# First feed-forward tile in two token halves, round 1 key scores multiplied early

## The diff under test

Tile 0 of the first feed-forward becomes 32 slices of 256 tokens (16 for the first step's tokens, then 16 for the second's), with a lag of 3 between hidden product and projection. The plan starts it after the first step of round 0, and merges the second step (now with its own `chain_end`) into the first 24 pieces of work and round 1 into the rest. The key scores 2 and 3 (of round 1) are multiplied before round 0's product, into four banks of their own, and VectorE transposes them from PSUM. The low parts of w_out are made slice by slice between the other work of GpSimd. The low part of the second step's result is stored and loaded from SyncE's queue instead of ScalarE's.

```diff
         four = ctx.enter_context(nc.psum_tensor("att", [P, 4, 512], F32))
         att = [four[:, i, :] for i in range(3)]
-        hid = [four[:, 3, :], ctx.enter_context(nc.psum_tensor("hid", [P, 512], F32))[:, :]]
-        acc = [ctx.enter_context(nc.psum_tensor(f"acc{i}", [P, 512], F32)) for i in range(3)]
+        next_four = ctx.enter_context(nc.psum_tensor("acc", [P, 4, 512], F32))
+        hid = [four[:, 3, :], next_four[:, 0, :]]
+        acc = [next_four[:, 1 + i, :] for i in range(3)]
...
+        HALF_T = TT_ // 2
+        N0 = 2 * NF
+
+        def step0(t):
+            return NF * (t + 1) if t else 0
+
+        def tile_of(i):
+            return max(i // NF - 1, 0)
+
+        def cols_of(i):
+            return slice(HALF_T * (i // NF), HALF_T * (i // NF + 1)) if i < N0 else slice(0, TT_)
+
+        def in_bank(bank, i):
+            return bank[:, 0:HALF_T] if i < N0 else bank[:, :]
+
+        def slot(buf, i):
+            return buf[:, i % 4 // 2, HALF_T * (i % 2):HALF_T * (i % 2 + 1)] if i < N0 else buf[:, i % 2, :]
+
+        def users(i):
+            return max(i - 3, 0) if i < N0 else i - 1
+
+        def at_once(i):
+            return i < N0 or i % NF < 2
...
-            return [("X", 0), ("lo", 0), ("lo", 1), ("lo", 2), ("T", 0), ("mask", 0), ("K", 2), ("V", 0), ("K", 3), ("Y", 0),
-                    ("S", 0), ("Q", 1), ("R", 1), ("V", 1), ("root", 1), ("Y", 1), ("norm", 1), ("S", 1)]
+            return [("X", 0), ("lo", 0), ("lo", 1), ("lo", 2), ("T", 0), ("V", 0), ("root", 1), ("Y", 0), ("S", 0)]
+
+        def chain_end():
+            return [("Q", 1), ("R", 1), ("V", 1), ("Y", 1), ("S", 1)]
 
         def feed(t):
-            out = []
-            for f in range(NF + 2):
-                out += [("H", NF * t + f)] if f < NF else []
-                out += [("P", NF * t + f - 2)] if f >= 2 else []
+            out, n, lag = [], NF if t else N0, 2 if t else 3
+            for f in range(n + lag):
+                out += [("H", step0(t) + f)] if f < n else []
+                out += [("P", step0(t) + f - lag)] if f >= lag else []
             return out
...
-        plan = [("K", 0), ("K", 1), ("root", 0), ("norm", 0), ("Q", 0)] + chain(0) + [("x", 0)]
+        EARLY, SWITCH = 6, 24
+        plan = [("K", 0), ("K", 1), ("root", 0), ("norm", 0), ("K", 2), ("Q", 0), ("K", 3)] + chain(0)
+        plan += [("part", f) for f in range(EARLY)] + [("x", 0)]
         for t in range(NR):
             steps = feed(t)
-            if t + 1 < NR:
-                begin, end = (10, 27) if t == 0 else (2, 27)
-                steps = merged(steps, chain(t + 1), begin, end) + [("x", t + 1)]
+            if t == 0:
+                first, rest = steps[:SWITCH], steps[SWITCH:]
+                steps = merged(first, chain_end(), 2, 20) + merged(rest, chain(1), 0, len(rest) - 4) + [("x", 1)]
+                for f in range(EARLY, NF):
+                    steps.insert(steps.index(("H", f - EARLY)) + 1, ("part", f))
+            elif t + 1 < NR:
+                steps = merged(steps, chain(t + 1), 2, 27) + [("x", t + 1)]
...
             def kb_load(s):
-                if s <= 2:
+                if s == 2:
                     sp.wait_ge(kq_p, 4 * s)
...
-                if r == 0:
-                    src = four[rows, :, :].rearrange("p b (n i) -> p i b n", i=CK)[:, cols]
+                if r < 2:
+                    src = (four, next_four)[r][rows, :, :].rearrange("p b (n i) -> p i b n", i=CK)[:, cols]
...
             def project(i):
-                t, f = i // NF, i % NF
-                if t == 0 and f % QF == 0:
-                    pe.wait_ge(w_lo_set, W_PARTS * (KM + f // QF + 1))
+                t, f, tok = tile_of(i), i % NF, cols_of(i)
+                if i < NF:
+                    pe.wait_ge(w_lo_set, W_PARTS * KM + f + 1)
...
-                    last = split_product(acc[m][:, :], w_out_hi[:, f, cols], w_out_lo[:, f, cols],
-                                         act_hi[:, i % 2, :], act_lo[:, i % 2, :], f == 0, f == NF - 1)
+                    last = split_product(acc[m][:, tok], w_out_hi[:, f, cols], w_out_lo[:, f, cols],
+                                         slot(act_hi, i), slot(act_lo, i), f == 0, f == NF - 1)
```

More of the change, by code:

```diff
@@ L140, in build @@
         st_y0_lo = [sem("st_first_y_lo_g0"), sem("st_first_y_lo_g1")]
-        ld_x0, ld_x = sem("ld_x0"), [sem(f"ld_x_{k}") for k in range(KM)]
+        ld_x0, ld_x = [sem("ld_x0_first"), sem("ld_x0_second")], [sem(f"ld_x_{k}") for k in range(KM)]
         h_p, relu_set, g_set, gh_set, gl_set = sem("h_p"), sem("relu_set"), sem("g_set"), sem("gh_set"), sem("gl_set")
@@ L163, in build, with two_on @@
         NS = NJ * NR
+        HALF_T = TT_ // 2
[14 more added lines that the diff above has]
+            return i < N0 or i % NF < 2
+        def two_on(i):
+            return i >= N0 and i % NF + 2 < NF
         def chain(r):
@@ L213, in build @@
             plan += steps + [("result", t)]
-        KA = [("K", 0)] + [w for w in plan if w[0] in "KQ" and w[1] >= 2]
+        KA = [("K", 0)] + [w for w in plan if w[0] in "KQ" and w[1] >= 2 and w != ("K", 3)]
         KA_AT = {w: n for n, w in enumerate(KA)}
-        BANKS, BEFORE = {}, {}
-        ring = [w for w in plan if w[0] in ON_PE and w not in (("K", 0), ("K", 1), ("Q", 0), ("K", 2), ("K", 3), ("S", 0), ("S", 1))]
-        for i, w in enumerate(ring):
[L227 to L232, removed]
+        BANKS, BEFORE, last_in = {}, {}, {}
+        BANKS["K", 0], BANKS["K", 1] = (0, 1), (2, 3)
+        BANKS["K", 2], BANKS["K", 3] = (4, 5), (6, 7)
+        for point in ("X", "T", "V", "Y"):
+            BANKS[point, 0] = (0, 1)
+        BANKS["Q", 0] = BANKS["S", 0] = (2, 3)
+        ring = [w for w in plan if w[0] in ON_PE and w not in BANKS]
+        for i, w in enumerate(ring):
+            BANKS[w] = (2 * i % 3, (2 * i + 1) % 3)
+        for w in [w for w in plan if w[0] in ON_PE]:
+            BEFORE[w] = tuple(last_in.get(b) for b in BANKS[w])
+            for half, b in enumerate(BANKS[w]):
+                last_in[b] = (w, half)
+            BANKS[w] = tuple((att + [hid[0], hid[1]] + acc)[b] for b in BANKS[w])
         def inverse_work(r):
@@ L250, in vector_order @@
             us = {"K": 1.2, "X": 2.4, "T": 2.4, "Q": 1.8, "R": 1.2, "V": 1.2, "S": 1.6, "Y": 2.4, "H": 2.05, "P": 2.05}
-            on_ve = {"norm": 2.2, "mask": 1.3, "X": 1.2, "T": 1.2, "Q": 1.4, "R": 1.1, "S": 1.1, "Y": 1.4, "weights2": 2.3, "split": 1.8}
-            out, todo, pe, ve = [], [], 4.0, 4.0
+            on_ve = {"norm": 2.2, "X": 1.2, "T": 1.2, "Q": 1.4, "R": 1.1, "S": 1.1, "Y": 1.4, "weights2": 2.3, "split": 1.8}
+            out, todo, pe, ve, opening = [], [], 4.0, 4.0, True
             free = {}
@@ L278, in vector_order @@
                         pe = max(pe, ve)
-                    pe += 2.5 if w == ("X", 0) else us[what] * (2 if i < 2 and what not in "HP" else 1)
+                    scale = 0.5 if what in "HP" and i < N0 else 2 if opening and what in "TVYSQ" else 1
+                    pe += 2.5 if w == ("X", 0) else us[what] * scale
+                if w == ("x", 0):
+                    pe, opening = max(pe, 66.0), False
                 if what == "root":
                     flush(i, ("gather", 2))
-                    todo += [("norm", i, 0, 2.2)] * (i > 1) + inverse_work(i)
-                    free["norm" if i > 1 else "inv", i, 0] = max(pe, ve) + 1.0
+                    todo += [("norm", i, 0, 2.2)] * (i > 0) + inverse_work(i)
+                    free["norm" if i > 0 else "inv", i, 0] = max(pe, ve) + 1.0
                 elif what == "K" and i % 2 == 1:
@@ L290, in vector_order @@
                     ve = max(ve, pe) + on_ve[what]
-                    if w not in (("R", 0), ("Q", 0)):
+                    if w not in (("R", 0), ("Q", 0), ("T", 0)):
                         out.append((what, i, 0))
@@ L360, in y_store @@
                 for g in range(NG):
-                    for src, dst, done in ((y_hi, yh_v, yh_set), (y_lo, yl_v, yl_set))[:1 if s < 2 else 2]:
+                    for src, dst, done, first in ((y_hi, yh_v, yh_set, st_y0_hi), (y_lo, yl_v, yl_set, st_y0_lo))[:2 if s else 1]:
                         sp.wait_ge(done, 2 * s + g + 1)
@@ L366, in y_store @@
                                          src[rows, g].bitcast(F32).rearrange("d (n b) t -> d n (b t)", b=NB)
-                                         ).then_inc(st_y if s > 1 else st_y0_hi[g], 16)
+                                         ).then_inc(st_y if s > 1 else first[g], 16)
             def x_first(j):
@@ L372, in x_first @@
                     cols = slice(P * (NG * j + g), P * (NG * j + g + 1))
-                    sp.dma_start(x_hi[:, :, cols].bitcast(F32), xh_v[:, :, cols]).then_inc(ld_x0, 16)
+                    sp.dma_start(x_hi[:, :, cols].bitcast(F32), xh_v[:, :, cols]).then_inc(ld_x0[j], 16)
+                    if j:
+                        sp.wait_ge(st_y0_lo[g], N_ST // 4 * (j + 1))
```

(149 more changed lines are left out.)

9 lines of the change are left out of this document (1 added, 8 removed).

## The computation

```python
# attention, q, k, v: (4, 8, 768, 48), beta: (4, 8, 768)
k_n = k / (np.linalg.norm(k, axis=-1, keepdims=True) + 1e-06)
for t in range(768):
    y[:, :, t] = np.einsum('bhd,bhde->bhe', q[:, :, t], state)
    v_old = np.einsum('bhde,bhd->bhe', state, k_n[:, :, t])
    state = state + beta_t * np.einsum('bhd,bhe->bhde', k_n[:, :, t], v[:, :, t] - v_old)
x = y as (3072, 384)
x = np.maximum(x @ w_in, 0.0) ** 2 @ w_out                    # w_in (384, 2048), w_out (2048, 384)
out = np.maximum(np.maximum(x @ w1, x @ w2), x @ w3) @ w_out2  # w1..w3 (384, 768), w_out2 (768, 384)
```

## Where the time went without the edit

| | before |
|---|---|
| median of 3 runs | 914.99 us (914.33 to 916.83) |
| the profiled execution | 914.14 us, span 912.3 us |
| TensorE busy | 850.7 us (93%) |
| VectorE busy | 433.9 us (48%) |
| ScalarE busy | 318.2 us (35%) |
| GpSimd busy | 181.7 us (20%) |
| first feed-forward matmul starts at | 86.62 us |

### One profiled run, no edit

The page is one execution under the profiler, slowest core; times in us unless marked ns, Lnnn a source line. Parts: engine busy times, 40 slices in busy tenths (PEclk is TensorE's granted clock), DMA queues, the critical chain, the costliest instruction groups (busy, mean ns, idle before and its releaser), DMA issues.

```text
span 912.3 us, 22377 instructions
## 1 busy us (share of the span) xinstructions
PE 850.7 (93%) x9952; PEld 711.5 (78%) x9952; DVE 433.9 (48%) x604; ACT 318.2 (35%) x522; POOL 181.7 (20%) x143
## 2 busy tenths in 40 slices
PE   4375999999999999999999999999999999999997
PEld 4364877787778777877778787888888888888886
DVE  6967979917951797169611112213232232323222
ACT  3321543354336433543354346642121211212111
POOL 1293322132223122313232314320000000000000
PEclk7566999999999999999999999999999999999999
DMA  9446015512451345134513146011020202010001
GB/s 295 144 113 179 17 55 144 172 48 85 115 157 37 90 121 156 37 91 121 152 42 82 34 131 250 1 47 58 1 70 1 70 1 70 0 36 1 15 21 35
DMA packets 51664, 75.11 MB, mean 82 GB/s; under 512 B 5616, under 2 KB 33136, under 8 KB 51184
## 3 DMA queue, kind: packets, MB, share of 16 engines
q1 hardware_dynamic: 48064, 71.82, 26.6%
q10 hardware_dynamic: 3504, 1.87, 0.8%
HBM read 54.79 MB, written 18.87 MB: 81 GB/s over the span
## 4 chain that ended last, share of the span: by engine, by line
PE 85%; DVE 6%; DMA 3%; issue 2%; ACT 1%; POOL 1%; SPq 1%; POOLq 0%; ACTq 0%; DVEq 0%
PE att L978 46%; PE acc L978 26%; PE hid L978 12%; DVE gb L722 2%; DMA x_lo<-x_lo_scratch 1%; POOL act_lo L489 1%; DMA w_raw<-in_w 1%; DMA x_lo_scratch<-y_lo 1%; DVE bv L882 1%; ACT act_hi L510 0%; DVE gb L720 0%; ACT am L510 0%; DVE rw L819 0%; DVE rw L830 0%; DVE rw L824 0%
## 5 line engine op out<-in xcount | busy, mean ns | idle before, releaser
L489 POOL TENSOR_TENSOR act_lo<-act,act_hi 128x512 fp32r<-128x512 f32 x96 | 131.4, 1370 | 385.3 <-ACT act_hi L510 378.8
L510 ACT ACTIVATE act_hi<-act 128x512 fp32r<-128x512 f32 x132 | 83.3, 631 | 247.5 <-DVE act L963 143.7
L963 DVE TENSOR_TENSOR act<-att,act 128x512 f32<-128x512 f32 x72 | 49.8, 692 | 186.5 <-PE att L978 186.5
L978 PE MATMUL acc<-act_hi,w_out_hi 128*128 128x512 f32 x288 | 117.2, 407 | 1.5 <-POOL act_lo L489 0.9
L978 PE MATMUL acc<-act_lo,w_out_hi 128*128 128x512 f32 x288 | 112.5, 391 | 0.0
L978 PE MATMUL acc<-act_hi,w_out_lo 128*128 128x512 f32 x288 | 112.4, 390 | 0.0
L978 PE MATMUL att<-x_hi,w_in_hi 128*128 128x512 f32 x144 | 58.9, 409 | 8.8 <-DMA x_lo<-x_lo_scratch 8.8
L978 PEld LDWEIGHTS acc<-act_hi,w_out_hi 128*128 128x128 f32 x288 | 54.0, 188 | 16.7 <-POOL act_lo L489 4.5
L978 PE MATMUL att<-w_in_hi,w_lo 128*128 128x512 f32 x162 | 63.4, 391 | 0.0
L978 PE MATMUL att<-x_hi,w_lo 128*128 128x512 f32 x162 | 63.3, 391 | 0.0
L978 PE MATMUL att<-w_in_lo,w_hi 128*128 128x512 f32 x162 | 63.3, 391 | 0.0
(11 more groups left out here) (131 smaller groups left out, 1508.7 us busy)
## 6 DMA issues: line engine op xcount, KB each, us to landing
kb<-in_k_t SPq DMA_DIRECT2D x24, 192.0 KB, 3.4
qb<-in_q_t SPq DMA_DIRECT2D x24, 192.0 KB, 3.4
bv<-in_v_tok SPq DMA_DIRECT2D x12, 384.0 KB, 3.1
kn<-in_k_tok SPq DMA_DIRECT2D x12, 384.0 KB, 3.3
x_hi_scratch<-y_hi SPq DMA_DIRECT2D x48, 96.0 KB, 2.7
x_scratch<-x_out SPq DMA_DIRECT2D x6, 768.0 KB, 3.6
out<-x_out SPq DMA_DIRECT2D x45, 96.0 KB, 2.2
ka<-in_k_t SPq DMA_DIRECT2D x22, 192.0 KB, 3.2
```

The source lines that it names most:

```text
L489: nc.gpsimd.tensor_tensor(act_lo[:, i % 2, :], act[:, i % 2, :], act_hi[:, i % 2, :].bitcast(F32), ALU.subtract).then_inc(gl_set, 1)
L510: return nc.scalar.activation(dst, src, ACT.Copy, scale=scale)
L963: nc.vector.tensor_tensor(a, hid2[(3 * i + j) % 4][:, :], a, ALU.max).then_inc(max_set, 1)
L978: return nc.tensor.matmul(dst, lhsT, rhs, start=start, stop=stop)
```

## Measured

About level: a run takes 0.26% more time than it did.

The change made the kernel slightly slower: 916.17 us median (915.76 to 920.32) against 914.69 us before in the same runs, ratio 1.0026 with a 95% interval of 1.0013 to 1.0038. The prediction was 910.5 us, range 903 to 919: the time lies inside the range, but the change went the other way. In what follows a piece is one hidden product or one projection of the feed-forward (9 matmuls), and the border is the place where TensorE goes from tile 0 to tile 1.

A forecast was written before the change was run, and what follows sets the result against it. The prediction took the kernel to be bound, where the change acts, by the hand-over from attention to the feed-forward. Its terms, -19.5 + 7.5 + 6 + 1.5 = -4.5 us, gave 910.5 us, range 903 to 919.

The forecast's parts named there:

- the term of 1.5 us: End of tile 0: 1.5 us allowed for less room for round 1's store and load, and for GpSimd stalls.
- The 9.8 us: Before tile 0: time from y_hi to the start of the feed, taken to be the same 9.8 us after the change.
- The early start: Start of tile 0: 256 tokens start alone, so the feed starts near 67 us, some 19.5 us earlier.
- The first result: Attention before tile 0: the first result's y_hi put at about 56.5 us.
- the 67 that the forecast went on with: Start of tile 0: time in us near which the feed would start after the change, against 86.62 before.
- The second step's five products: Inside tile 0: five attention products move behind the early start and cost about 7.5 us with gaps.
- Twice as many matmuls of half the width: Tile 0: 576 matmuls of 256 columns for 288 of 512, at 0.124 us each, 71.5 against 65.5 us, 6 us lost.
- The rival that weight loads would set 0.145 us: Tile 0: weight loads don't hide behind 256 columns, halves cost 18 us instead of 6, time 922 us; slower given 0.18.
- let the low clock cancel: Start of tile 0: first matmuls run at the low clock as before, 9 in 4.21 us, so no net effect.

## Looking back

### Why the prediction was wrong

The forecast was 910.5 us, 4.5 us faster; the kernel became 0.26% slower, 916.17 against 914.69 us. That is inside the stated range of 903 to 919 us, but the direction was wrong.

- The main cause: TensorE waits for the next tile's input, x, which is round 1's attention result, stored to DRAM and loaded again. When tile 0 was done, at 173.4 us and 7.1 us earlier than before, the x of tile 1 wasn't there. TensorE idled 3.0 and 1.7 us and ran the next matmuls at the low clock, 2.7 us more: 7.4 us, the whole lead. With the load of that x left out (tile 1 then uses tile 0's x again) and all else kept, the kernel took 908.34 us against 914.13 us for the one before, ratio 0.9934, and tile 1 took 92.8 us, as before the change (92.6), and not 101.1.
- The step that failed is the term of 1.5 us that the forecast allowed for less room at the border of the tiles and for stalls on GpSimd; the border alone cost 7.4 us, and TensorE's list of waits from 66 to 262 us has none for GpSimd. The forecast saw that round 1 of attention ends closer to the end of the tile, but never compared two times: what TensorE still has to do after round 1's last result (8.4 us after the change, half-size pieces; 14.7 us before it) and what the way of that result to DRAM and back takes (14.7 us, from 165.0 us to 179.68 us). The 9.8 us that it took for the same way from the first tile is over 8.4 us already. On the longer way SyncE issues all eight stores itself, the load waits for the last of them, and the store of tile 0's sums runs beside the load (x_lo landed in 5.6 us against 4.3).
- The early start, the gain from letting 256 tokens start alone: forecast 19.5 us, measured 17.86 us. The first result was written from 57.42 us on, forecast 56.5, and from there to the feed took 11.3 us and not 9.8; in it the load of x took 4.8 us against 3.7 us before. (56.5 and 9.8 add up to 66.3 us, and not to the 67 that the forecast went on with.)
- The second step's five products, which moved behind the start: forecast 7.5 us, measured 7.7 us. That is the growth of all attention products inside tile 0, from start to start, from 20.0 us to 27.6 us; the five groups alone add up to 7.7 us too.
- Twice as many matmuls of half the width: forecast 6 us, measured 3.2 us (feed-forward matmuls inside tile 0 took 75.3 us against 72.1). They stood 0.120 us apart, forecast 0.124. The rival that weight loads would set 0.145 us, a figure that no row had shown, didn't come. The Trainium skill, page "TensorE: Matmul & The Clock Gate", section "Wait — 56ns, not 53.3ns?", gives N / 2.4 GHz and about 2.5 ns for back-to-back matmuls at the high clock. By it an estimate for 256 columns is 0.109 us; the measurement decides, and is 13 ns over N / 2.4 GHz at 256 columns and at 512 (0.2267 us).
- So up to the end of tile 0 the sum came out: 17.9 - 7.7 - 3.2 is 7.0 us, as the trace shows, and the forecast had 6.0 us. That is in part luck, as the gain was put 1.6 us too high and the cost of the halves 2.8 us too high.
- The forecast let the low clock cancel, because the first matmuls of tile 0 had it in both kernels. They did, but the new wait brought a second slow stretch: granted clock 0.78 from 172 to 180 us, 1.00 with matmuls on zeros put into the wait. That kernel took 913.97 us against 915.35 us for the one before (ratio 0.9989, the change 1.0026). The same page of the Trainium skill, section "HAM oscillation — how this bites in real kernels", says that a TensorE that waits long enough for DMA between stretches of work starts the next one cold. This trace agrees: behind the waits of 3.0 and 1.7 us the 512-column matmuls stood 0.43 us apart, and 0.23 us at the high clock.
- Was round 1 late because of its place in the plan? Moved 3 pieces later, the wait grew from 4.8 to 7.5 us and the ratio to 1.0052. Packed to end 8 pieces earlier, the wait fell to 0.9 us, but the result came only 2.1 us earlier and tile 0 ended 6.6 us later, and the ratio was 0.9984: VectorE holds the front of the round, and the packing alone costs 4.2 us (912.56 against 908.34 us without the load). With only its back moved, by some 6 pieces, the result came 2.4 us earlier, the wait was 1.3 us and the ratio 0.9972 (0.9953 to 0.9992). So the wait follows the place in the plan, and VectorE limits how far it can be mended in this way.

What stays open is how the 7.4 us divide between the late stores, the single x buffer and the store of tile 0's sums beside the load; these weren't taken apart. The trace after is 1.1 us further behind inside tile 1 and 0.6 us in the rest; the first goes with a later stretch at the low clock (below), the second wasn't looked into.

### What to carry to other kernels

When a stage gets earlier or shorter, ask at its end, and not only at its start, what the next stage needs and when that is ready: write down the end of the producer, the way through DRAM, and the work that is left to cover it. Cutting a tile into halves also halves the cover that a lag of so many pieces gives, and a plan that spreads other work "up to n pieces before the end" moves with it. A wait on TensorE costs more than its length, here 2.7 us on top of 4.7.

### What the runs showed of the hardware

A wait of 1.7 us alone was followed by the low clock in some executions and not in others. TensorE stood for 1.69 us ahead of the values of round 1 in the change, and the granted clock stayed 1.00 from 134 to 142 us, as it did behind 1.68 us in the kernel whose round 1 ended later. With nearly the same wait (1.69 to 1.71 us) it was 0.79 in the kernel without the load, with the back of round 1 moved, and with the matmuls on zeros. The change, and then the kernel with the back of round 1 moved:

```profile
133.31 1.15 PE L1040 MATMUL att<-bv,tt 64*64 64x48 f32 x64 [1.69 <-DVE bv L944]
```

```profile
133.57 1.15 PE L1040 MATMUL att<-bv,tt 64*64 64x48 f32 x64 [1.71 <-DVE bv L944]
```

Behind it, matmuls of 256 columns stood 0.12 us apart in the first and 0.21 us in the second. Later in tile 1 it was the reverse: after a wait of 1.63 us the change fell to 0.53 from 242 to 245 us, and the kernel before, after 1.66 us, stayed at 1.00. This moves single profiled executions by 1 to 2 us, which is most of the 1.4 us by which the change was behind at the end of tile 1, and differences of that size between two traces need the medians.
